# A state increment's matrix multiply in three 32-column tiles in place of one of 96 columns

### What does this kernel compute?

```python
for t in range(S):
    new_re = ar * S_re - ai * S_im
    new_im = ar * S_im + ai * S_re
    kv = np.einsum('bhd,bhe->bhde', k[:, :, t], v[:, :, t])
    S_re, S_im = (new_re + kv, new_im)
    y[:, :, t] = np.einsum('bhd,bhde->bhe', q[:, :, t], S_re)
...
h = x @ w_in                       # 384 -> 2048
g = np.where(h > 0.0, h, np.exp(np.minimum(h, 0.0)) - 1.0)
x = g @ w_out                      # 2048 -> 384
...
h = np.maximum(np.maximum(x @ w1, x @ w2), x @ w3)   # 384 -> 768
return h @ w_out                   # 768 -> 384
```

### Which lines change?

Each head's increment, one multiply with 96 weight columns, becomes three multiplies with 32 weight columns each, into output partitions 0 to 31, 32 to 63 and 64 to 95. The streamed operand is the same each time.

```diff
@@ -1278,7 +1278,8 @@
                 dst, done = filling(pe, "inc", n)
                 for h in range(H):
                     cols = slice(h // 2 * DP, h // 2 * DP + DS) if h % 2 == 0 else slice(h // 2 * DP + DS, h // 2 * DP + DP)
-                    last = mm(dst[0:D2, cols], kr[:, h, :], values(e)[:, cols], True, True)
+                    for r in range(0, D2, 32):
+                        last = mm(dst[r:r + 32, cols], kr[:, h, r:r + 32], values(e)[:, cols], True, True)
                 last.then_inc(done, 1)
```

### What does the profiler show before the change?

The page is one execution under the profiler, slowest core; times in us unless marked ns, Lnnn a source line. Parts: engine busy times, 40 slices in busy tenths (PEclk is TensorE's granted clock), DMA queues, the critical chain, the costliest instruction groups (busy, mean ns, idle before and its releaser), DMA issues.

```text
span 898.3 us, 14185 instructions
## 1 busy us (share of the span) xinstructions
PE 834.2 (93%) x5584; PEld 712.9 (79%) x5584; DVE 425.3 (47%) x628; ACT 488.2 (54%) x731; POOL 318.1 (35%) x254
## 2 busy tenths in 40 slices
PE   0168989899999999999999999999999999999998
PEld 0158979888888888888888888888888888888886
DVE  6679795857475747574757422333112121202120
ACT  7778778586868686868686535643121121112111
POOL 1064643534343434343434323555122131313021
PEclk9998999999999999999999999999999999999999
DMA  7684353453435352534352533011010202000000
GB/s 301 167 220 127 94 177 92 144 159 111 140 93 161 108 144 90 165 104 134 100 168 66 161 119 147 0 49 75 13 59 0 71 1 71 0 36 1 24 13 35
DMA packets 70146, 88.43 MB, mean 98 GB/s; under 512 B 15296, under 2 KB 52672, under 8 KB 69568
## 3 DMA queue, kind: packets, MB, share of 16 engines
q1 hardware_dynamic: 70080, 87.53, 31.8%
HBM read 59.13 MB, written 28.39 MB: 97 GB/s over the span
## 4 chain that ended last, share of the span: by engine, by line
PE 85%; issue 4%; ACT 4%; POOL 3%; DVE 3%; DMA 1%; SPq 0%; DVEq 0%; ACTq 0%; POOLq 0%
PE bank L1243 83%; ACT t L704 2%; POOL gl L593 1%; PE bank L1258 1%; DMA ai<-in_a_im 1%; DVE t L944 1%; POOL wol L593 1%; POOL t L590 1%; DVE t L947 1%; DVE sc L947 0%; ACT L707 0%; ACT cs L704 0%; ACT woh L704 0%; ACT sn L704 0%; ACT xh L704 0%
## 5 line engine op out<-in xcount | busy, mean ns | idle before, releaser
L593 POOL TENSOR_TENSOR gl<-ge,gh 128x512 fp32r<-128x512 f32 x96 | 131.5, 1373 | 246.1 <-ACT gh L704 246.1
L947 DVE TENSOR_TENSOR hm<-bank,hm 128x512 f32<-128x512 f32 x72 | 49.8, 692 | 225.0 <-PE bank L1243 223.2
L1243 PE MATMUL bank<-gh,woh 128*128 128x512 f32 (+1 forms) x336 | 125.1, 372 | 1.2 <-POOL gl L593 1.2
L1243 PE MATMUL bank<-xh,wah 128*128 128x512 f32 x324 | 126.0, 389 | 0.0
L1243 PE MATMUL bank<-xl,wah 128*128 128x512 f32 x324 | 126.0, 389 | 0.0
L1243 PE MATMUL bank<-xh,wal 128*128 128x512 f32 x324 | 126.0, 389 | 0.0
L1243 PE MATMUL bank<-xh,wih 128*128 128x512 f32 (+1 forms) x336 | 123.5, 368 | 2.6 <-DVE ge L944 1.3
L1243 PE MATMUL bank<-xh,wil 128*128 128x512 f32 (+1 forms) x336 | 121.2, 361 | 0.0
L1243 PE MATMUL bank<-xl,wih 128*128 128x512 f32 (+1 forms) x336 | 121.1, 361 | 0.0
L1243 PE MATMUL bank<-gl,woh 128*128 128x512 f32 (+1 forms) x336 | 121.0, 360 | 0.0
L1243 PE MATMUL bank<-gh,wol 128*128 128x512 f32 (+1 forms) x336 | 120.9, 360 | 0.0
(11 more groups left out here) (86 smaller groups left out, 1524.5 us busy)
## 6 DMA issues: line engine op xcount, KB each, us to landing
q_cols<-qp SPq DMA_DIRECT2D x24, 384.0 KB, 2.8
k_cols<-kp SPq DMA_DIRECT2D x24, 384.0 KB, 3.5
qt<-q_cols SPq DMA_DIRECT2D x24, 384.0 KB, 4.2
kt<-k_cols SPq DMA_DIRECT2D x24, 384.0 KB, 3.7
vv<-in_v SPq DMA_DIRECT2D x12, 448.0 KB, 5.3
qd<-in_q SPq DMA_DIRECT2D x12, 384.0 KB, 5.1
kd<-in_k SPq DMA_DIRECT2D x12, 384.0 KB, 6.3
x_rows<-x2s SPq DMA_DIRECT2D x6, 768.0 KB, 5.4
```

Source lines behind the costliest of these rows:

```text
L593: return nc.gpsimd.tensor_tensor(dst, whole, high.bitcast(f32), ALU.subtract)
L947: return nc.vector.tensor_tensor(dst, a, b, op)
L1243: return nc.tensor.matmul(dst, lhsT, rhs, start=start, stop=stop)
```

### What were the times without the change?

| | before |
|---|---|
| median of 3 runs | 900.9 us (900.48 to 901.97) |
| span of the profiled execution | 898.3 us |
| TensorE multiplies (PE) | 834.2 us busy, 93%, 5,584 recorded |
| TensorE weight loads (PEld) | 712.9 us busy, 79% |
| VectorE / ScalarE / GpSimd | 47% / 54% / 35% busy |
| share of PE in the chain that ended last | 85% |
| increment multiplies recorded | 320 (50.0 to 456.2 us) |

### What was expected?

TensorE was taken to set the end, nearly always busy from 100 to 460 us. Per increment 0.02 + 0.10 + 0.11 = 0.23 us more, times 17 = 3.9 us, on 900.9 gives about 904.8 us, range 901.0 to 908.0.

### Faster or slower?

About level: a run takes 0.2% less time than it did.

The kernel with the change takes 898.88 us (median of 20 runs, 896.09 to 901.90), the kernel before 900.54 us beside it (20 runs, 899.13 to 901.97): a ratio of 0.998, 95% interval 0.9971 to 0.999. The change makes the kernel faster by 1.7 us, where 3.9 us slower was forecast.

A forecast was written before the change was run, and what follows sets the result against it.

The forecast's parts named there:

- 0.23 us more: Cost forecast per increment: 0.02 us for the multiplies, 0.10 us going into the outputs, 0.11 us coming out.
- the price of a small multiply: In each increment, 48 small multiplies at 27.5 ns take 1.32 us, 0.02 more than the 16 wide ones.
- three rows: Score, increment and output multiplies: 106, 81 and 27.5 ns each at 128, 96 and 32 weight columns; cost follows columns loaded.
- changes of tile shape: At each increment, entering and leaving 32-column tiles loses 0.10 us and 0.11 us, as read at the outputs.
- The rival named for the other side: Streamed columns set the small multiplies' price, two neighbouring tiles at once: increment 0.43 us less, near 893 us; faster 0.13.
- 17 increments: About 17 of 20 increments stand alone between wide multiplies and on the path: 17 x 0.23 = 3.9 us.

### Why was the prediction wrong?

It forecast 3.9 us slower (904.8 us, 901.0 to 908.0); the kernel became 1.7 us faster, 898.88 us. Three narrow multiplies in three different tiles take together less than the wide one that they replace, so an increment costs 0.27 us less where 0.23 us more was forecast; only the 13 increments after about 180 us shorten the kernel.

**What fell: the price of a small multiply.** The prediction put the 48 small multiplies of an increment at 27.5 ns each, 1.32 us, because the kernel's output multiplies, also with 32 weight columns, take that, and it read a cost by weight columns into three rows (106, 81 and 27.5 ns at 128, 96 and 32 columns). The trace of the change shows 16 ns, 0.79 us for 48. The output multiplies stream 128 columns and the increments 64 or 48, and it is the stream that sets the price of a small one: with 112 columns streamed the small multiplies of the increment took 32 ns. The three rows could not show this. Between 128 and 32 weight columns (both with 128 streamed) the number of column tiles taken in turn changed too, from one to four, and no row had 32 weight columns with a short stream.

**The main cause of the gain: multiplies in different 32-column tiles run side by side.** Distances between the starts of neighbouring recorded multiplies, read inside an increment, away from its edges and from changes of tile (64 and 48 columns alternate, so the first column is for 56 on average):

| | 64 or 48 streamed | 112 streamed |
|---|---|---|
| one multiply of 96 columns | 85 ns | 96 ns |
| 32 columns, neighbours in the same tile | 49 ns | 96 ns |
| 32 columns, the three tiles in turn | 16 ns | 32 ns |

In turn, three multiplies of 32 columns take together what one takes in a single tile: 48 against 49 ns, and 96 against 96. That is less than the 85 ns of the 96-column multiply that they replace, and this is the gain.

With nothing changed but the order of the same 48 multiplies, all heads in one tile and then all in the next, an increment took 2.15 us in place of 0.91 and the kernel 916.3 us in place of 898.9. In that order the split is a loss against the 1.30 us of before. The order that gains comes from the innermost loop of the change. A check on the outputs, which take four tiles in turn and stream 128 columns: a single tile's price of 49 ns and 0.84 ns for each of the 72 columns more gives 109 ns, a quarter of it 27 ns, against 27.5 measured. The 109 ns are an estimate.

The Trainium skill says in "TensorEngine Tiling (Array Packing)", Key Properties, that different tiles can load weights and multiply in parallel. The order of the same multiplies shows it here: 16 against 49 ns.

**Why the 96-column multiply was so dear, and where the split stops paying.** With 112 columns streamed the wide multiply keeps the pace of a narrow one in a single tile, 96 ns, so there the stream is its bound. With 64 or 48 streamed the narrow one falls to 49 ns and the wide one only to 85, so there something other than the stream holds it. What is left is the load of its 96 weight columns; no run changed the weight columns without the tile shape, so the load as cause is inferred. The Trainium skill, "TensorE: Matmul & The Clock Gate", section LDWEIGHTS, gives a load P / 1.2 ns for P columns, which is an estimate of 80 ns for 96; the measured 85 ns (81 on average over an increment) are near it. With 112 columns streamed three narrow multiplies in turn cost the same 96 ns as the wide one, and with the changes of tile shape the split increment took 1.66 us against 1.46: the kernel 906.75 us against 900.1 (one run each).

**What held: the changes of tile shape.** 0.10 us going in and 0.11 us coming out were read from the outputs. Measured at the increment: 0.09 us more going in, 0.12 us coming out and 0.03 us in the interval behind. Against 0.51 us saved in the multiplies (1.30 - 0.79) this leaves 0.27 us per increment. The Trainium skill names a drain of TensorE at a change of tiling mode, in "TensorEngine Tiling (Array Packing)", Key Properties; here 0.09 us going in and 0.12 us coming out go with such a change.

**The rival named for the other side, that the streamed columns set the price and neighbouring tiles run at once, had the right mechanism,** and was told as the less likely. It spoke of two tiles at once; three ran. Its size was too large, 0.43 us an increment and 893 us for the kernel: it had 0.66 us for the 48 multiplies where 0.79 were measured, and 17 increments on the path.

**How much reaches the end: 13 increments, not 17, and not all of them.** With only the last 13 split, from about 186 us on, the kernel took 897.7 us against 900.3 us (ratio 0.9978, 0.9968 to 0.9988): the whole gain. With only the first 7 split it took 900.4 us (ratio 1.001, 0.9996 to 1.0025): none. The prediction had counted 17 increments as on the path and took their cost to reach the end nearly in full. Up to 180 us TensorE waits again and again for transfers, VectorE and GpSimd, and gains nothing from being done sooner. The stretch of 100 to 200 us in the trace with the change (length, busy time of PE, PEld, DVE, ACT, POOL, granted clock, DMA share, GB/s):

```profile
100.00:200.00 100.00, 89.55 (x1032) 83.83 (x1032) 70.14 (x99) 77.74 (x114) 46.14 (x36) 0.98 0.43 126
300.00:400.00 100.00, 99.80 (x937) 83.28 (x934) 65.09 (x100) 72.44 (x110) 42.61 (x37) 1.00 0.41 121
```

In the first row TensorE is busy 89.6 us of 100; in the kernel before it was 90.8: the time saved in the multiplies turned into idle time. In the second it is busy throughout, and the saving shortens the kernel. The prediction saw the 90.8 and still took the stretch as on the path. Of the 13 x 0.27 = 3.5 us that are saved later, 0.87 us are lost again as three waits for ScalarE's copy of a chunk's sums (0.29 us each), and 2.64 us are left: from the last long wait of the early part to the start of the second block TensorE took 418.60 us (182.69 to 601.29) in place of 421.24.

**What stays open.** The whole change gained 1.7 us (0.9 to 2.6 by its interval) and the late part alone 2.6 us. The intervals overlap. The early part differs from one execution to the next by more than that: TensorE's wait for VectorE's `xl`, the last long one of that part, ended at 180.0 us before, 182.7 with the change, 181.8 with the early increments alone, and 178.5 in a kernel whose increments were slower than those of before (96 columns, 112 streamed). At 60 us the chain of work that ended last passes through the load of `ai`. It took 7.98 us in the execution of the change and 5.27 in that of before:

```profile
60.94 7.98 DMA ai<-in_a_im
```

```profile
60.54 5.27 DMA ai<-in_a_im
```

With the late increments alone split it took 5.40 us, with the early ones alone 5.45, with all split and the small multiplies ordered tile by tile 7.88, and with all split and 112 columns streamed 5.36. These single traces show no rule by which increments are split or by how long they take. The times fit an uneven early part: the 20 executions of the change lie 5.8 us apart (896.09 to 901.90), the 20 of before 2.8, and the nine with the late increments alone 2.3. Whether the early splits make a late start likelier was not tried.

### What carries over to other kernels?

A narrow fp32 multiply was priced here by its streamed columns and by how many tiles its neighbours keep busy, not by its weight columns; take the price from a row with the same stream, and put multiplies of different column tiles next to each other in the queue. Where the weights are wide and the stream is short (96 against 48 or 64 here), three narrow tiles in turn were cheaper than one wide multiply. With 112 columns streamed they were not, and three narrow ones in the same tile were dearer at either length. Count only the occurrences in stretches where the engine never waits, and look at each place where it will arrive early for the next engine it then waits on.

### What was not expected of the hardware?

- Neighbours in three different column tiles ran three times as fast as neighbours in one tile, at both stream lengths (49 to 16 ns, 96 to 32 ns), as if each tile had its own stream.
- In one 32-column tile an fp32 multiply cost 0.84 ns more for each column streamed (96 against 49 ns per recorded multiply, 112 against 56 columns on average), and its weight load added nothing that the distances show.
- Where the 48 multiplies went tile by tile, their average was 42 ns and not 49, because the first multiplies of a tile overlap the last of the tile before (9 multiplies in 0.27 us around the change).
- Multiplies followed each other at 16 ns at a granted clock of 1.00. The Trainium skill, "TensorE: Matmul & The Clock Gate", section Back-to-back issue gap, has about 60 cycles, or 25 ns, as a floor for 1 to 64 columns; in column tiles taken in turn the measurement is below it, and the measurement decides.
